# The order of the sections of a batch, low parts of w_v on another engine, and the range verdict loaded before the last copies

## The diff under test

The lists are reordered: in the loop, `D0` and `E0` come ahead of `V2`, and `K15` comes ahead of `A2 2`; in `FIRST`, `K7` comes ahead of `A2 5`. ScalarE rounds the parts of w_v (numbers 6 to 13) at other steps, and their low parts are subtracted by VectorE at `K7` and no longer by GpSimd. Each engine loads the verdict into a register inside the first network, by its own `take_verdict`, and branches on it after the block; before, one statement after the block loaded it on all engines. TensorE's branch has a hint. ScalarE's wait for `over_added` asks for one more.

```diff
--- before.py
+++ after.py
@@ -25,16 +25,16 @@
 FRONT = [("R", 0), ("A1", 3), ("D", 4), ("E", 4), ("R", 1), ("R", 2), ("A2", 3), ("G", 3), ("K", 0), ("K", 1), ("A1", 4),
          ("D", 5), ("E", 5), ("K", 2), ("K", 3), ("A2", 4), ("G", 4), ("K", 4), ("A1", 5), ("K", 5), ("K", 6), ("A2", 5),
          ("K", 7), ("Q", 7), ("X", 6), ("X", 7), ("X", 8), ("V", 0), ("X", 9), ("X", 10), ("X", 11), ("V", 1)]
-BACK = [("V", 2), ("D", 0), ("E", 0), ("S", 2), ("R", 3), ("D", 1), ("E", 1), ("R", 4), ("R", 5), ("A1", 0), ("K", 8),
+BACK = [("D", 0), ("E", 0), ("V", 2), ("S", 2), ("R", 3), ("D", 1), ("E", 1), ("R", 4), ("R", 5), ("A1", 0), ("K", 8),
         ("D", 2), ("E", 2), ("K", 9), ("A2", 0), ("G", 0), ("K", 10), ("A1", 1), ("K", 11), ("D", 3), ("E", 3), ("K", 12),
-        ("A2", 1), ("G", 1), ("K", 13), ("A1", 2), ("K", 14), ("A2", 2), ("G", 2), ("K", 15), ("Q", 15),
+        ("A2", 1), ("G", 1), ("K", 13), ("A1", 2), ("K", 14), ("K", 15), ("A2", 2), ("G", 2), ("Q", 15),
         ("X", 0), ("X", 1), ("X", 2), ("V", 3), ("X", 3), ("X", 4), ("X", 5), ("V", 4), ("V", 5), ("S", 5)]
 ORDER = FRONT + BACK
 
 FIRST = [("D", 0), ("E", 0), ("D", 1), ("E", 1), ("A1", 0), ("D", 2), ("E", 2), ("A1", 1), ("A2", 0), ("G", 0), ("A1", 2),
          ("A2", 1), ("G", 1), ("D", 3), ("A2", 2), ("G", 2), ("X", 0), ("X", 1), ("X", 2), ("R", 0), ("A1", 3), ("X", 3),
          ("R", 1), ("X", 4), ("R", 2), ("X", 5), ("D", 4), ("A2", 3), ("G", 3), ("K", 0), ("K", 1), ("A1", 4), ("D", 5),
-         ("K", 2), ("K", 3), ("A2", 4), ("G", 4), ("K", 4), ("A1", 5), ("K", 5), ("K", 6), ("A2", 5), ("K", 7), ("Q", 7),
+         ("K", 2), ("K", 3), ("A2", 4), ("G", 4), ("K", 4), ("A1", 5), ("K", 5), ("K", 6), ("K", 7), ("A2", 5), ("Q", 7),
          ("E", 3), ("X", 6), ("X", 7), ("X", 8), ("E", 4), ("V", 0), ("X", 9), ("X", 10), ("X", 11), ("E", 5), ("V", 1)]
 
 TILES = [step for step in ORDER if step[0] in "RKV"]
@@ -49,10 +49,10 @@
 DVE_LOWS = tuple(range(NX))
 
 
-HIGH_STEPS = {("A1", 2): (0, 1, 2), ("X", 2): (3, 4, 5), ("K", 1): (6,), ("K", 2): (7,), ("K", 3): (8,), ("K", 4): (9,),
-              ("K", 5): (10,), ("K", 6): (11,), ("K", 7): (12, 13)}
-LOW_STEPS_DVE = {("G", 1): (0, 1, 2), ("X", 2): (3, 4, 5)}
-LOW_STEPS_POOL = {step: parts for step, parts in HIGH_STEPS.items() if step[0] == "K"}
+HIGH_STEPS = {("A1", 2): (0, 1, 2), ("X", 2): (3, 4, 5), ("K", 1): (6, 7), ("K", 2): (8, 9), ("K", 3): (10,), ("K", 4): (11,),
+              ("K", 5): (12,), ("K", 6): (13,)}
+LOW_STEPS_DVE = {("G", 1): (0, 1, 2), ("X", 2): (3, 4, 5), ("K", 7): tuple(range(6, 14))}
+LOW_STEPS_POOL = {}
 WEIGHTS_FOR = {("R", 0): (0, GD), ("K", 0): (1, GD), ("V", 0): (2, GF), ("X", 9): (2, GF)}
 
 NH = B * GF
@@ -354,6 +354,11 @@
 
                 reach(eng, outs_act if n % 2 == 0 else outs_dve, 3 * b + n // 2 + 1)
 
+            def take_verdict(eng):
+
+                eng.wait_ge(range_done, 1)
+                verdict[eng.engine] = eng.value_load(in_range[0:1, 0:1], min_val=0, max_val=1)
+
             block = every.enter_context(nc.Block())
 
             @block.sync
@@ -436,6 +441,8 @@
                 for b in range(B):
                     if b + 2 < B:
                         load_x2(b + 2)
+                    if attends and b == B - 1:
+                        take_verdict(sp)
                     for n in range(6):
                         store(b, n)
                 if not attends:
@@ -497,6 +504,8 @@
                     nc.gpsimd.memset(t[:, 0:1], 0.0)
                     last = nc.gpsimd.memset(t[:, S + 1:S + 2], 0.0)
                 last.then_inc(zeros2, 1)
+                if attends:
+                    take_verdict(pool)
 
             @block.scalar
             def _(act):
@@ -551,7 +560,7 @@
                 def excess(b, c):
 
                     hold(act, alpha_in[c % 3], b, 64, 32 * (c // 3 + 1))
-                    hold(act, over_added, b, 1, 0)
+                    hold(act, over_added, b, 1, 1)
                     alphas = alpha_rows(raw[c % 3])
                     nc.scalar.activation(junk[:, :, :], alphas, ACT.Relu, scale=-1.0, bias=bounds[:, 0:1],
                                          accum_out=over[:, 2 * c:2 * c + 1]).then_inc(below_done, 1)
@@ -704,6 +713,8 @@
                 high(NH - 1)
                 sigmoid(NH - 1, 1)
                 high(NH - 1, 1)
+                if attends:
+                    take_verdict(act)
                 for n in range(0, 6, 2):
                     out_copy(B - 1, n)
 
@@ -951,6 +962,8 @@
                 low(NH - 1)
                 gated(NH - 1, 1)
                 low(NH - 1, 1)
+                if attends:
+                    take_verdict(dve)
                 for n in range(1, 6, 2):
                     out_copy(B - 1, n)
 
@@ -1110,8 +1123,12 @@
                     if i < NH - 2:
                         add_to_outs(i - LAG)
                 hidden(NH - 1)
+                if attends:
+                    places.append(pe.mark_branch_hint_location())
                 for i in range(NH - 2 - LAG, NH):
                     add_to_outs(i)
+                if attends:
+                    take_verdict(pe)
 
     def general_attention(y_out):
 
@@ -1192,15 +1209,22 @@
                         nc.vector.reduce_sum(y_t[:, :, t], read[:, :, :].rearrange("p d e -> p e d"),
                                              axis=AX).then_inc(chain, 1)
 
+    verdict, places = {}, []
+
     with ExitStack() as outer:
         in_range = outer.enter_context(nc.sbuf_tensor("in_range", [1, 1], i32))
         y_out = [outer.enter_context(nc.semaphore(f"y_out{i}")) for i in range(6)]
         network("", True, in_range, y_out)
-        with nc.If(nc.values_load(in_range[0:1, 0:1], min_val=0, max_val=1) < 1):
+        for eng in (nc.sync, nc.gpsimd, nc.scalar, nc.vector):
+            eng.br_lt(verdict[eng.engine], 1, on_true="general_path", on_false="end_path")
+        nc.tensor.br_lt(verdict[nc.tensor.engine], 1, on_true="general_path", on_false="end_path").branch_hint(places[0])
+        with nc.body("general_path"):
             general_attention(y_out)
             with ExitStack() as inner:
                 network("general_", False, None, [inner.enter_context(nc.semaphore(f"general_y_out{i}")) for i in range(6)],
                         x_general)
+            nc.br("end_path")
+        nc.switch_bb("end_path")
 
         for s in y_out:
             nc.sync.wait_ge(s, 16 * B)
```

## The program it belongs to

```python
def _attn_ref(q, k, v, alpha):             # (4, 8, 768, 48) each
    B, H, S, D = q.shape
    state = np.zeros((B, H, D, D), dtype=np.float32)
    y = np.zeros_like(q)
    for t in range(S):
        state = alpha[:, :, t, :, None] * state + np.einsum('bhd,bhe->bhde', k[:, :, t], v[:, :, t])
        y[:, :, t] = np.einsum('bhd,bhde->bhe', q[:, :, t], state)
    return y

def _moe_ref(x, mu_k, mu_r, w_k, w_v, w_r):   # w_k 384x1024, w_v 1024x384, w_r 384x384
    x_prev = np.concatenate([zeros, x[:, :-1, :]], axis=1)
    xk = mu_k * x + (1.0 - mu_k) * x_prev
    xr = mu_r * x + (1.0 - mu_r) * x_prev
    k = np.maximum(xk @ w_k, 0.0)
    return 1.0 / (1.0 + np.exp(-(xr @ w_r))) * (k * k @ w_v)

def _moe2_ref(x, w_in, conv_w, w_out):        # w_in 384x1024, w_out 1024x384
    h = np.maximum(x @ w_in, 0.0)
    conv_out = sum(conv_w[k] * hp[:, k:k + S, :] for k in range(3))   # hp: h, zero row at each end
    return h * (1.0 / (1.0 + np.exp(-conv_out))) @ w_out

def reference(...):
    x = heads of _attn_ref side by side       # (4, 768, 384)
    return _moe2_ref(_moe_ref(x, ...), ...)
```

## Baseline

| what | value |
|---|---|
| time, median of 3 runs | 600.76 us (599.25 to 600.77) |
| the profiled execution: time, span | 600.34 us, 598.4 us |
| TensorE busy; granted clock, mean | 571.8 us (96%); 0.994 |
| VectorE, ScalarE, GpSimd busy | 440.7, 362.1, 47.6 us |
| one 128x384 tile product of TensorE, K or R step | 9 matmuls, about 1.5 us |
| one 128x384 product of VectorE, alone | 0.56 us |
| ScalarE's copies of one chunk's outputs | 9 copies, 2.5 us |
| subtraction for a low part of w_v on GpSimd | 1.00 to 1.34 us |
| start and end of the last copy of the outputs (VectorE) | 592.80, 593.36 us |
| store of one output tile, issue to landing | 2.0 us |

### Profiler output for the unedited kernel

How to read it: one execution, slowest core, us unless ns; L and a number is a source line. 1 busy time by engine, 2 the same in 40 slices (tenths; PEclk the granted TensorE clock), 3 DMA queues, 4 the chain that set the end, 5 groups by cost and what they waited for, 6 DMA issues and landing times.

```text
span 598.4 us, 11059 instructions
## 1 busy us (share of the span) xinstructions
PE 571.8 (96%) x3796; PEld 559.4 (93%) x3796; DVE 440.7 (74%) x667; ACT 362.1 (61%) x794; POOL 47.6 (8%) x52
## 2 busy tenths in 40 slices
PE   6999599999999999999999999999999999999996
PEld 6998598999998999998999999999999999999985
DVE  8989568975968975968975964868668667766664
ACT  3686585764665764665764665656566646656453
POOL 5103302100002100002100000000000000000000
PEclk9999889999999999999999999999999999999999
DMA  9970064522312522312500015600202202002002
GB/s 179 246 185 0 1 154 109 117 68 70 83 33 68 116 65 73 79 33 66 118 23 36 0 16 209 199 28 0 80 3 77 81 1 79 2 1 74 6 1 82
DMA packets 29079, 42.79 MB, mean 72 GB/s; under 512 B 3568, under 2 KB 21360, under 8 KB 29040
## 3 DMA queue, kind: packets, MB, share of 16 engines
q1 hardware_dynamic: 25584, 37.58, 24.2%
q10 hardware_dynamic: 3456, 4.72, 2.2%
HBM read 32.85 MB, written 9.44 MB: 71 GB/s over the span
## 4 chain that ended last, share of the span: by engine, by line
PE 50%; DVE 21%; ACT 13%; issue 9%; DVEq 0%; POOL 0%; ACTq 0%; POOLq 0%
PE ps_mm L104 12%; PE ps_mm L106 12%; PE ps_mm L105 12%; DVE cv L855 5%; DVE gate L864 5%; DVE cv L858 5%; ACT cv L601 5%; ACT gate L608 4%; PE ps_scores L971 3%; PE ps_y L998 2%; ACT h L592 2%; PE ps_y L999 2%; PE ps_y L1000 2%; DVE sqs L813 2%; PE ps_update L988 1%
## 5 line engine op out<-in xcount | busy, mean ns | idle before, releaser
L518 ACT ACTIVATE xT<-ps_y 32x128 f32<-32x128 f32 (+2 forms) x207 | 55.7, 269 | 42.5 <-PE ps_y L1000 40.4
L808 DVE TENSOR_TENSOR sq<-relu 128x384 f32<-128x384 f32 x64 | 37.2, 583 | 54.8 <-ACT relu L661 53.4
L104 PE MATMUL ps_mm<-sqs,wv 128*128 128x384 f32 x192 | 65.4, 341 | 4.3 <-POOL wv L471 4.3
L104 PE MATMUL ps_mm<-xm_k,wk 128*128 128x384 f32 x192 | 68.0, 354 | 0.0
L106 PE MATMUL ps_mm<-sqs,wv 128*128 128x384 f32 x192 | 65.1, 339 | 0.0
L105 PE MATMUL ps_mm<-sqs,wv 128*128 128x384 f32 x192 | 65.1, 339 | 0.0
L106 PE MATMUL ps_mm<-xm_k,wk 128*128 128x384 f32 x192 | 64.5, 336 | 0.0
L105 PE MATMUL ps_mm<-xm_k,wk 128*128 128x384 f32 x192 | 64.5, 336 | 0.0
L608 ACT ACTIVATE gate<-cv 128x768 f32<-128x768 f32 (+1 forms) x33 | 27.3, 828 | 59.3 <-DVE cv L858 55.7
L477 POOL TENSOR_TENSOR qd<-raw,qd 112x512 f32<-112x512 f32 x24 | 34.1, 1420 | 277.9 <-DVE qd L756 277.9
L870 DVE TENSOR_TENSOR gs<-gate,gs 128x768 fp32r<-128x768 f32 (+1 forms) x33 | 30.8, 934 | 28.9 <-ACT gs L614 28.9
(11 more groups left out here) (142 smaller groups left out, 1589.4 us busy)
## 6 DMA issues: line engine op xcount, KB each, us to landing
raw<-in_qka SPq DMA_DIRECT2D x48, 192.0 KB, 4.1
vz<-in_v SPq DMA_DIRECT2D x24, 288.0 KB, 3.3
raw<-in_qka SPq DMA_DIRECT2D x48, 96.0 KB, 3.6
x_scratch<-rs ACTq DMA_DIRECT2D x24, 192.0 KB, 1.9
x<-x_scratch SPq DMA_DIRECT2D x12, 384.0 KB, 4.4
out_y<-ys SPq DMA_DIRECT2D x24, 192.0 KB, 2.0
sq_landing<-in_w_k SPq DMA_DIRECT2D x3, 512.0 KB, 5.0
stage<-in_w_in SPq DMA_DIRECT2D x3, 512.0 KB, 5.4
```

The costliest lines, as they stand in the source:

```text
L104: nc.tensor.matmul(out_ap, w_hi, x_hi, start=first, stop=False)
L518: last = nc.scalar.activation(xT[q0:q0 + rows, g, 1 + c * CH:1 + (c + 1) * CH], y_bank(b, c)[r0:r0 + rows, p * CH:(p + 1) * CH], ACT.Copy)
L808: nc.vector.tensor_tensor(sq[n % 2][:, :], relu[n % 4][:, :], relu[n % 4][:, :], ALU.mult).then_inc(sq_done, 1)
```

## Timing with the edit

Change in run time: -1.8%.

The changed kernel takes 589.93 us (median of 4 runs, 588.75 to 590.66) where the kernel before takes 600.74 us in the same comparison: ratio 0.9824, 95% interval 0.9801 to 0.9848, 10.8 us less. The profiled execution took 589.49 us, its span is 585.3 us.

A forecast was written before the change was run, and what follows sets the result against it. TensorE, busy 96% of the span, was taken to bound the kernel, so only its stalls can be won: 3.9 + 1.2 + 3.5 + 0.8 = 9.4 us less, giving 591.4 us, range 587.5 to 596.

The forecast's parts named there:

- the first: Start of each later batch: scans ahead of V2's product remove three 1.29 us waits before the scores, 3.9 us.
- the second: Loop: K15 between K14 and A2 hides three 0.6 us waits for the masked scores; some comes back, 1.2 us.
- the third: First batch: VectorE makes w_v's eight low parts after K7's square, so V0 starts 3.5 us earlier, about 72.3 us.
- the fourth: End of the kernel: the verdict's loads leave the 5.0 us after the last copy, the last store stays; 0.8 us.
- GpSimd's contention: First batch: the low parts end at about 72.3 us, not 73.1 us, since VectorE runs without GpSimd beside it.
- The route to a slower kernel: Subtractions at 1.15 us delay V0 by 2 us, square 15 holds V3 2 us per batch: about 603 us; slower 0.03.

## Afterwards

### Why the prediction held, and where its steps missed

The forecast was 591.4 us (587.5 to 596), 9.4 us less than before; measured are 589.93 us, 10.8 us less. The total held, in part by luck: of its four terms the first was right but for a wait that it lacked, the second was somewhat low, the third far too low for a wrong reason, and the fourth was not there.

The main cause of the outcome is that TensorE idles less in two places of about equal weight; in both, VectorE had come late. **The order of the loop** is worth 5.8 us: with it alone the kernel took 595.15 us (ratio 0.9903, interval 0.9875 to 0.9931). **The low parts of w_v on VectorE and not on GpSimd**, with their high parts rounded earlier, make the rest, about 5 us: with everything else changed and only these subtractions back on GpSimd the kernel took 596.22 us, no better than with the loop's order alone. So put back they cost 6.3 us. Of these, 3.7 us are there at the start of V0, the first tile of the product with w_v, 1.5 us more come up to the first scores of the loop, where TensorE waits 3.0 us and not 2.2 us for VectorE, and the rest goes with a lower clock (0.988 to 0.997 in the ten runs, 0.996 to 0.999 in those of the changed kernel).

1. *With the scans of the next batch ahead of V2's product on VectorE, three waits of 1.29 us ahead of the scores are saved.* Right in its mechanism. Before, VectorE idled 2.72 us for V2's tile and then made the keys, and the scores waited 1.29 us; after, GpSimd's product is done 1 us before the scores. In rounds 2 and 3 the whole of it is kept. In round 1 it was replaced by a wait that the forecast lacked: the third R tile waits 2.16 us for V2's product, which now stands behind the scans, because VectorE comes late out of the first batch (1.0 us of it idle until ScalarE's sum of the excess) while TensorE comes 6.6 us early. With the loop's order alone, where TensorE arrives late, this wait does not exist.

2. *K15, the last K tile, ahead of the outputs saves 1.2 us, since ScalarE's nine copies give some back.* Little came back: a full round fell from 89.8 to 88.05 us, by 1.79 us, where the two waits in it had been 1.28 and 0.58 us. That leaves 0.5 us for this move in each of three rounds, about 1.5 us. The two moves of the loop were not run apart; this split is read from the waits.

3. *V0 starts 3.5 us earlier, at 72.3 us.* It started at 69.20 us, 6.6 us earlier. The step that failed is where the subtractions start: the forecast put them behind K7's square at 68.6 us. They stand ahead of it in VectorE's step and started at 65.31 us; they also took 3.84 us and not 4.5 us. With K7 put back behind the outputs they started at the same 65.31 us and the kernel took 589.81 us, so with the subtractions on VectorE, K7's place, to which the forecast gave the gain, is worth nothing that was measured.

   From the scores of chunk 4 to V0 it took 27.44 us before and 19.98 us after, 7.5 us less. It has two parts. The mask of chunk 5 ended 16.94 us after these scores before and 14.13 us after. That is GpSimd's contention, which the forecast named but counted at 0.8 us: with GpSimd doing eight subtractions that nobody reads, the mask ended after 17.14 us, V0 came 2.95 us later than in the changed kernel, 3.4 us counted from the same scores, and a square of VectorE took 729 ns in the mean and not 552; the whole kernel took 591.43 us, 1.5 us more. The other part is the way from the mask's end to V0, 10.50 us before and 5.85 us after. With the real low parts back on GpSimd it took 4.33 us, though there the mask ended only after 19.81 us, so this part needs no change of the engine: it belongs to the high parts being rounded by K6 and to K7's place together. The trace of before shows why the former matters: the last two parts were rounded at 72.88 us, behind nine copies of 2.51 us. The early high parts were not tried alone.

   A part of these gains is the clock. Before, TensorE idled 2.82 us and 4.34 us in this stretch. Its granted clock was 0.66 of full speed in the mean between 65 and 70 us, where the outputs of chunk 5 took 4.5 us and not 2.8 us, and at V0's start matmuls followed each other at 0.32 us, the 1.2 GHz level, and not at 0.17 us, the 2.4 GHz level. After, the granted clock is 1.00 from 48 to 96 us. This was not so in every run of such a kernel: with K7 put back, V0 at the same 69.20 us and a granted clock of 0.90 from 76 to 90 us, the first scores of the loop came 1.15 us later.

4. *The verdict's loads leave the end: 0.8 us.* Nothing is measured: with this part alone the kernel took 600.65 us, ratio 1.0004 (0.9987 to 1.0022). The forecast read the 5.0 us between the last copy and the end of the span as work on the path. After, it is 2.6 us, but time less the last copy's end is 6.98 us before and 6.79 us after.

The route to a slower kernel, subtractions at 1.15 us each on VectorE and square 15 late by 2 us in every batch, did not come: eight subtractions took 3.84 us, 0.48 us each from start to start, and no wait for `sqs` is shown.

The sum came near because the errors lay on both sides, which is luck: V0's gain was 3.1 us and K15's 0.3 us above the forecast, while the new wait took 2.16 us and the end brought 0.2 us and not 0.8 us. That leaves 0.6 us more than forecast. Between V0 and the first scores of the loop 1.2 us more were won (20.19 us before and 19.87 us after, where 1.29 us went and 2.16 us came), which fits the slow matmuls at V0's start before, and the second network gave back 0.3 us.

### What to carry to other kernels

Read a late product back through the engine's own pace, not only through the wait that stands last: GpSimd was named by a 4.3 us wait, but its presence beside VectorE cost another 3 us upstream of it, and moving work from GpSimd to a busier VectorE made VectorE's chain shorter. What is won at one point need not reach the end: of 2.95 us that contention cost at V0, the kernel's time showed 1.5 us. Before sizing a move, look up in which order one step of an engine does its parts; here that order, and not the list of steps, set the start. A gain near the end of a span should be checked against the time of the execution, since the recorded span can become shorter by itself.

### What the runs showed of the hardware

- GpSimd's work held VectorE up. A square of 128x384 took VectorE 0.56 us alone, 1.14 to 1.29 us beside one of GpSimd's subtractions and 2.18 us beside two in a row. A scan with two inputs from SBUF took 1.23 us alone and 2.19 us when it began 0.08 us behind a product of GpSimd of 1.19 us (changed kernel, 10.28 us). The mask, whose data come from PSUM, took 1.32 us with a subtraction beside the last 0.4 us of it and 1.37 us without. The page "SBUF — State Buffer" of the Trainium skill, section "Who interferes with whom", says that a VectorE instruction with two SBUF inputs contends with a GpSimd instruction that reads SBUF, and that the port they share is locked and not split. These traces agree within 0.2 us: for the scan of 2.19 us, 1.1 us of GpSimd's product were left and its own 1.23 us; for the square of 2.18 us, 1.8 us of GpSimd's two subtractions and its own 0.56 us.
- The clock, and with it the time, varied from run to run. Of the kernel before, 17 runs beside the last experiments took 598.86 to 602.96 us, with mean granted clocks of 0.997 down to 0.988. The four of the changed kernel lay within 1.9 us, at 0.996 to 0.999. But two kernels with nearly its first batch spread more: with K7 put back 588.10 us at 1.000 to 592.11 us at 0.994, with the old load of the verdict 589.69 us at 0.998 to 592.27 us at 0.991. So no run here shows that the changed kernel holds its clock better in general.
- Each engine's branch taken from a register loaded early shortened the recorded span by about 2.3 us and left the time as it was (600.65 us beside 600.71 us).
